# Products of the identity in TensorE's five waits between attention and experts

**Profiler page.** One profiled execution on the slowest core, in us unless ns is written; L12 is line 12 of the kernel. 1 busy time (PEld: TensorE's weight loads), 2 busy tenths in 40 slices (PEclk: granted clock), 3 DMA queues, 4 the chain that ended last, 5 costly groups with the idle time before them and its releaser, 6 DMA issues.

```text
span 1152.2 us, 17895 instructions
## 1 busy us (share of the span) xinstructions
PE 1092.3 (95%) x6224; PEld 908.2 (79%) x6225; DVE 410.7 (36%) x1032; ACT 377.7 (33%) x742; POOL 139.8 (12%) x167
## 2 busy tenths in 40 slices
PE   6999999939999999999959999999999999999998
PEld 4777777728899889998847887887887887887886
DVE  4645555481222252222435433223223223223222
ACT  4555555611211151112524432222222222222222
POOL 4001000555000030000323231001001000000000
PEclk9999999968999999999979999999999999999999
DMA  8567670526921115111221012002001000001000
GB/s 244 165 216 239 201 232 35 218 94 240 395 77 36 36 55 200 36 36 36 72 65 28 1 37 73 1 1 73 1 1 55 18 0 36 0 0 37 1 1 36
DMA packets 44419, 95.92 MB, mean 83 GB/s; under 512 B 7376, under 2 KB 11472, under 8 KB 43856
## 3 DMA queue, kind: packets, MB, share of 16 engines
q1 hardware_dynamic: 40368, 82.14, 20.9%
q0 software_dynamic: 4000, 13.11, 3.5%
HBM read 54.35 MB, written 40.89 MB: 83 GB/s over the span
## 4 chain that ended last, share of the span: by engine, by line
PE 87%; DVE 3%; POOL 3%; DMA 2%; issue 2%; ACT 2%; SPq 1%; POOLq 1%; DVEq 0%; ACTq 0%
PE banks L1438 22%; PE banks L1424 21%; PE banks L1372 12%; PE banks L1385 11%; PE banks L1237 7%; PE banks L1199 5%; PE banks L1218 5%; POOL x_sorted L608 1%; PE banks L1306 1%; DMA xe<-x_sorted 1%; PE banks L1411 1%; PE banks L1360 1%; PE banks L1248 1%; DVE g_lo L1166 1%; DVE g L1163 1%
## 5 line engine op out<-in xcount | busy, mean ns | idle before, releaser
L1163 DVE SCALAR_TENSOR_TENSOR g<-relu,banks 128x512 f32<-128x512 f32 x96 | 66.1, 688 | 287.5 <-ACT relu L765 287.5
L765 ACT ACTIVATE relu<-banks,three 128x512 f32<-128x512 f32 x96 | 66.2, 690 | 295.3 <-PE banks L1424 295.3
L1438 PE MATMUL banks<-w_out_hi,g_hi 128*128 128x512 f32 x384 | 152.8, 398 | 2.9 <-DVE g_lo L1166 2.9
L1424 PE MATMUL banks<-yt_hi,w_in_hi 128*128 128x512 f32 x384 | 150.1, 391 | 1.5 <-DVE yt_lo L1145 1.5
L1424 PE MATMUL banks<-yt_hi,w_in_lo 128*128 128x512 f32 x384 | 149.9, 390 | 0.0
L1424 PE MATMUL banks<-yt_lo,w_in_hi 128*128 128x512 f32 x384 | 149.9, 390 | 0.0
L1438 PE MATMUL banks<-w_out_lo,g_hi 128*128 128x512 f32 x384 | 149.7, 390 | 0.0
L1438 PE MATMUL banks<-w_out_hi,g_lo 128*128 128x512 f32 x384 | 149.5, 389 | 0.0
L1372 PE MATMUL banks<-xe_hi,w_hi 128*128 128x256 f32 x448 | 128.6, 287 | 4.4 <-DVE xe_lo L1102 2.7
L1372 PE MATMUL banks<-xe_lo,w_hi 128*128 128x256 f32 x448 | 127.7, 285 | 0.0
L1372 PE MATMUL banks<-xe_hi,w_lo 128*128 128x256 f32 x448 | 127.7, 285 | 0.0
(11 more groups left out here) (184 smaller groups left out, 1598.2 us busy)
## 6 DMA issues: line engine op xcount, KB each, us to landing
qk_raw<-in_qk_t SPq DMA_DIRECT2D x16, 778.0 KB, 5.2
w_raw<-in_w SPq DMA_DIRECT2D x24, 512.0 KB, 7.2
x_sorted<-zeros SPq DMA_DIRECT2D x20, 512.0 KB, 7.5
xe<-x_sorted SPq DMA_DIRECT2D x14, 512.0 KB, 4.0
y_sorted<-ye SPq DMA_DIRECT2D x14, 512.0 KB, 3.0
v_raw<-in_v SPq DMA_DIRECT2D x16, 384.0 KB, 9.1
x_plain<-x_all SPq DMA_DIRECT2D x4, 1536.0 KB, 12.9
out_y<-od SPq DMA_DIRECT2D x6, 1024.0 KB, 4.3
```

What stands on the lines that cost most here:

```text
L765: nc.scalar.activation(relu3[:, j % 2, :], bank[j % 2][:], ACT.Relu, bias=three[:]).then_inc(f_relu, 1)
L1163: nc.vector.scalar_tensor_tensor(g6[:, j % 2, :], relu3[:, j % 2, :], 6.0, bank[j % 2][:], ALU.min, ALU.mult).then_inc(g6_ready, 1)
L1424: last = nc.tensor.matmul(bank[j % 2][:], w[:, c, j * P:(j + 1) * P], y[:, p, c, :], start=n == 0, stop=n == 3 * KC - 1)
L1438: last = nc.tensor.matmul(bank[4 + r][:], g[:, j % 2, r * P:(r + 1) * P], w[:, j, :], start=j == 0 and n == 0, stop=j == J2 - 1 and n == 2)
```

**Timings so far.**

| what | value |
|---|---|
| time, median of 3 runs (lowest to highest) | 1156.16 us (1154.22 to 1156.25) |
| the profiled execution: its own time, its span | 1153.9 us, 1152.2 us |
| mean granted TensorE clock over the span | 0.978 |
| TensorE busy over the span | 1092.3 us (95%) |
| granted clock 212 to 213, 213 to 214, 214 to 217, 217 to 218 us | 1.00, 0.91, 0.50, 0.89 |
| granted clock 236 to 237, 237 to 238, 238 to 239 us | 1.00, 0.85, 0.50 |
| granted clock 240 to 265, 265 to 285 us | 0.50, 1.00 |
| DMA share 240 to 245, 285 to 315 us | 0.00, 1.00 to 1.05 |

**Computes.**

```python
x = attention(q, k, v)                      # 4 x 8 heads, 768 keys, width 64, window 128, 4 sinks
logits = x @ w_gate + modality_bias[modality_id]
e_idx = np.argmax(logits, axis=1)           # one of 8 experts for each token
gate_w = softmax(logits)[np.arange(N), e_idx]
for e in range(E):
    mask = e_idx == e
    h = np.maximum(x[mask] @ w1[e], 0.0)    # 512 -> 1024
    out[mask] = gate_w[mask, None] * (h @ w2[e])
h = out @ w_in                              # 512 -> 2048
y = (h * np.clip(h + 3.0, 0.0, 6.0) / 6.0) @ w_out
```

**Modification.** A function `keep_clock(n)` lets TensorE multiply the identity by itself n times, into a bank that holds nothing at that time. It is called ahead of five waits, with 6, 11, 24, 22 and 8 products. In the search for the first tile's rows, each of the 24 steps gets one more matmul, of `ones` with the mask, 256 columns wide. None of these results is read.

```diff
             pe.wait_ge(consts, CONSTS)
 
+            def keep_clock(n):
+                for _ in range(n):
+                    nc.tensor.matmul(bank[5][:, 0:P], ident[:], ident[:], start=True, stop=True)
+
             def band_attention():
@@
             with pe.If(fits == 1):
                 band_attention()
+                keep_clock(6)
             with pe.If(fits == 0):
                 each_head(pe, all_keys_head)
@@
             turn_logits(1)
+            keep_clock(11)
             pe.wait_ge(onehot_ready, 1)
             flat = oh[:].rearrange("p e t -> p (e t)")
             nc.tensor.matmul(bank[6][:, 0:NE * TILES], earlier[:], flat, start=True, stop=True)
             nc.tensor.matmul(bank[7][:, 0:NE * TILES], ones[:], flat, start=True, stop=True).then_inc(counted, 1)
 
 
+            keep_clock(24)
             for t in range(TILES):
                 pe.wait_ge(in_first_ready, t + 1)
+                nc.tensor.matmul(bank[5][:, 0:TE], ones[:], in_first[:, t, :], start=True, stop=True)
                 for r in range(TE // P):
                     last = nc.tensor.matmul(bank[0][:, 2 * r:2 * r + 2], in_first[:, t, r * P:(r + 1) * P], token[:, t, :],
                                             start=t == 0 and r == 0, stop=False, skip_group_check=True)
             last.then_inc(first_found, 1)
+            keep_clock(22)
@@
             turn_rows(0)
+            keep_clock(8)
             pe.wait_ge(routed, 1)
```

**Estimate beforehand.** Between attention and experts, a chain from TensorE through VectorE and GpSimd's 24 scatters to DMA was taken as the bound. Sum: 1156.2 - 1.5 + 0.3, about 1155.0 us; predicted 1154.9 us, range 1152.3 to 1157.6.

**After the run.** New time over old: 1.0044, so close to no change.

The changed kernel takes 1159.74 us (median of 11 runs, 1156.03 to 1162.57); the kernel before took 1154.55 us beside it (11 runs, 1153.77 to 1156.83). The ratio is 1.0044, with a 95% interval of 1.0033 to 1.0055. The profiled execution took 1159.25 us with a span of 1157.5 us, against 1152.2 us before. Its TensorE clock is better, 0.991 for 0.978, and its time is worse.

The account below looks back on a forecast made before the run.

Parts of the forecast that it names:

- a gain of 1.5 in the gate stage: Ahead of the gate's first 24 transposes, six products fill the 1.59 us wait, keep the clock and save about 1.5 us.
- 0.3 in the search for the first tile's rows: 24 matmuls added to the search may start the scatters up to 0.8 us later; 0.3 us was taken.
- that count as free: Added matmuls outside the gate stage and the search for the first tile's rows got no term in the sum.
- That gain becomes a longer wait: First expert tile's matmuls would gain 2 to 3 us, but the second tile waits for rows arriving after the last scatter.
- The side: Whole kernel: faster by over 0.2% at chance 0.30, within 0.2% at 0.53, slower by over 0.2% at 0.17.
- The strongest way to slower: Clock falls anyway, products and added matmuls take twice as long, search and scatters end some 6 us later: about 1161 us.

**Why the prediction was wrong.**

**The main cause is where code lies, which the sum had no term for.** The forecast was 1154.9 us: a gain of 1.5 in the gate stage, less 0.3 in the search for the first tile's rows, with every other matmul counted as free because it fills a wait. It started from 1156.2 us, the median of three runs; beside the changed kernel the kernel before took 1154.55, and the changed kernel 1159.74. The step that failed is that count as free. The change adds 332 instructions ahead of the loop over the expert tiles, and so moves the loop. At the end of the first tile TensorE jumps over the code for half-filled tiles; in the changed kernel that jump lands in code that isn't there. The branch takes 6.77 us for 0.34, and TensorE is idle for 4.58 us. With 332 instructions added to the kernel before in a branch that is never taken, nothing more executed, the same branch took 5.97 us and the kernel 1161.32 us; with all products executed but the loop moved by 512 instructions in all, the branch took 0.34 us and the kernel 1155.43 us. Together these two runs show that the position costs the time; without the shift, the products leave the kernel within 0.2% of before. With most of the next weights left out of the DMA queues and the code where the change puts it, the branch took 3.80 us and the idle time was 1.56 us: about 3 us of the wait go with the weights in the queues.

The dense layer's loop, which the change moves as well, paid once more: the jump back after its first pass took 3.55 us for 0.21, and TensorE was idle for 0.98 us. With the loop moved by 512 instructions this jump, too, took 0.21 us.

The Trainium skill, "Runtime: NRT & Kernel Launch", section "Instruction fetch mechanics", says that code is fetched in 16 KiB blocks of 256 instructions, and that a taken branch whose target isn't in the loaded pages waits for a fetch. The traces agree: the records are of 16,384 bytes, and in three kernels the long branch ended 1.4 us after such a record. The page gives no price for such a jump; here it took 3.3 to 3.8 us with the queues empty or less than half full and 6.0 to 6.8 us behind the weights.

**"That gain becomes a longer wait" was right and not the end of it.** The forecast said that the first tile's 2 to 3 us end in the wait for the second tile's rows. They do: the wait rose from 1.70 to 3.89 us, and the rows came at the same time, since they wait for the last scatter. But with the longer wait the clock fell. The stretches of the changed kernel (us, busy of each engine, granted clock, DMA share, GB/s):

```profile
282.00:284.00 2.00, 0.29 (x2) 0.29 (x3) 0.00 (x0) 0.00 (x0) 0.00 (x0) 0.79 1.11 452
284.00:286.00 2.00, 2.00 (x10) 1.90 (x9) 0.52 (x1) 0.87 (x2) 0.00 (x0) 0.50 0.98 410
286.00:288.00 2.00, 2.00 (x9) 1.65 (x8) 0.86 (x2) 0.30 (x1) 0.00 (x0) 0.86 1.02 426
288.00:290.00 2.00, 0.90 (x4) 0.40 (x3) 0.69 (x1) 0.59 (x1) 0.00 (x0) 1.00 0.99 410
...
294.00:296.00 2.00, 2.00 (x12) 2.00 (x11) 0.00 (x0) 0.00 (x0) 0.00 (x0) 0.50 1.03 410
```

The clock fell to 0.50, the 1.2 GHz level, with the second tile's transposes, and again after the wait for code. So the slow clock moved from the first tile, where it cost nothing, to the second. That the products alone did this is not shown: with only the 332 unexecuted instructions added the wait was 2.79 us, and the clock fell to 0.52 too. From the second tile's first transpose to the wait for code it took 5.19 us, where before it took 3.69 to the first product, and the 24 products behind that wait took 4.59 for about 3.0. The third tile thus began 5.65 us later, at 314.99 us for 309.34. By parts it is 4.58 for the wait for code, 1.5 and 1.6 for the slow clock, less the 1.34 us that the third tile waited for its rows before, less a wait of 0.29 and 0.1 of earlier start: 5.9. A slow second tile alone did not make the loss: the kernel with the loop moved by 512 instructions had one too, and took 1155.43 us.

**The gate stage: size right, gain given back.** The forecast took 1.5 us from the gate's first 24 transposes and let it pass on to the end; they gained 1.62. But VectorE's fourth operation on the logits then came while GpSimd was still splitting weights, and took 1.52 us for 0.36, until 0.21 us after the last split; in the kernel before it came just as GpSimd ended. The first scatter left at 244.69 us, as before at 244.70. With GpSimd's last two splits replaced by zeros, in the kernel with the loop moved by 512 instructions, the operation took 0.36 us and the kernel 1153.95 us instead of 1155.43. Even so no gain over the kernel before is shown: the ratio is 0.9998, with 1.0 in its interval. The Trainium skill, "SBUF — State Buffer", section "SBUF: two separate sides", says that VectorE and GpSimd share a port pair that whoever starts first holds for its whole instruction, also against a VectorE operation with two SBUF inputs while GpSimd reads SBUF; this operation is one. The traces agree: in three kernels it ended 0.21 us after GpSimd's last split.

That the six products kept the clock up is not shown, so that this term came out as forecast may be luck. With only the unexecuted instructions added to the kernel before, TensorE waited 1.58 us at the same place with no product to fill it, and the transposes ran at full clock all the same:

```profile
213.90 2.89 PE L1308 MATMUL banks<-ident,x_all 128*128 128x128 f32 x24 [1.58 <-DVEq L897]
```

**The search for the first rows cost nothing.** The forecast allowed 0.3 us for the 24 added matmuls. VectorE read the result at 249.19 us for 249.11, and GpSimd issued the gather at 250.33 for 250.35.

**The side was missed with its mechanism.** The strongest way to slower was put as a search at half clock, 1161 us. The time came near it by luck: the search ran at a granted clock of 1.00.

**What to carry to other kernels.**

Instructions that fill a wait are free on their engine and not in its program: whatever they push back, loops and jumps above all, may meet a load of code. Here this showed as "issue" idle time and as one long branch, not as a slower instruction. When a change adds code, compare the longest branch of each engine's rows before and after, and ask what the DMA queues do at the first pass of each loop. A faster stretch pays only where the next engine is ready for it: look at what the receiver shares with others at the new, earlier time.

**What the runs showed of the hardware.**

- A jump into code that was not loaded held TensorE's sequencer for 3.3 to 3.8 us with the DMA queues empty or less than half full and for 6.0 to 6.8 us with the queues full. Later passes of the same loop paid nothing: the median of its branches stayed at 0.20 us.
- Position decided whether a loop's first jump back met a load. The dense layer's loop runs some 1,650 instructions a pass by the trace; its first jump back took 0.21 us in the kernel before and with 512 instructions ahead of it, and 3.55 to 3.56 us with 332.
- A VectorE operation with two SBUF inputs that began while GpSimd subtracted in SBUF took 1.50 to 1.52 us for 0.36, and ended 0.21 us after GpSimd.
- The clock after a wait was not the same from run to run: after 1.58 to 1.59 us of idle time ahead of the gate stage it was 0.50 in one kernel and 1.00 in another, and after 1.70 us ahead of the second tile it stayed at 1.00, where after 2.79 to 3.99 us it fell to 0.50.
